# Half of the last tile's first product made from whole float32 operands, in three layouts of the array

## The edit

In the last tile the blocks of the upper half (n = 184 to 191) no longer use the split parts in product 1. They multiply the unsplit float32 x (`x_raw`) by the unsplit float32 weights (`stage2`), which still lie in SBUF. Blocks 184 and 185 use the whole 128x128 array, blocks 186 to 189 two column halves of 64, and blocks 190 and 191 are made together in quarters of 64x64: in the first turn each block takes its own half of the contraction rows, in the second the other half, with a wait for the first turn in between. Product 1 of 191 therefore comes in the place of 190, ahead of product 2 of 187. Splits, ScalarE's and VectorE's work and product 2 stay as they are.

```diff
+        def whole_weights(ft):
+            piece = next(m for m in range(NP) if pieces2[m][1] and pieces2[m][2] <= ft < pieces2[m][3])
+            return staged(STAGE2, stage2, pieces2, piece).rearrange("p (f k c) -> p f k c", k=KT, c=P)[:, ft - pieces2[piece][2], :, :]
+
+        def whole_columns(n):
+
+            ft = n % FT
+            w, x = whole_weights(ft), x_raw[1][:, :].rearrange("p (k n) -> p k n", n=NT)
+            dst = bank[4 + ring(n)]
+            for kt in range(KT):
+                first, final = kt == 0, kt == KT - 1
+                if ft < 10:
+                    last = mm(dst[:, :], w[:, kt, :], x[:, kt, :], start=first, stop=final)
+                else:
+                    for o in range(2):
+                        half = slice(Q2 * o, Q2 * o + Q2)
+                        last = mm(dst[half, :], w[:, kt, half], x[:, kt, :], start=first, stop=final)
+            last.then_inc(h_ready, 1)
+
+        def whole_quarters(n):
+
+            x = x_raw[1][:, :].rearrange("p (k n) -> p k n", n=NT)
+            pe.wait_ge(h_used, before(n + 1) + 1)
+            for turn in range(2):
+                if turn:
+                    pe.wait_ge(quarters_done, 1)
+                for kt in range(KT):
+                    for i in range(2):
+                        rows = slice(Q2 * (i ^ turn), Q2 * (i ^ turn) + Q2)
+                        for o in range(2):
+                            half = slice(Q2 * o, Q2 * o + Q2)
+                            last = mm(bank[4 + ring(n + i)][half, :], whole_weights((n + i) % FT)[rows, kt, half], x[rows, kt, :],
+                                      start=turn == 0 and kt == 0, stop=turn == 1 and kt == KT - 1, skip_group_check=True)
+                last.then_inc(h_ready if turn else quarters_done, 2 if turn else 1)
...
-            if before(n) is not None:
+            if before(n) is not None and n != LAST - 1:
                 pe.wait_ge(h_used, before(n) + 1)
...
+            if t == 2 * TILES - 1 and ft >= FT // 2:
+                if ft < 14:
+                    whole_columns(n)
+                elif ft == 14:
+                    whole_quarters(n)
+                return
```

More of the change, by code:

```diff
@@ L251, in build @@
     w_hi_set, wp_hi_set, w_split = sem("w_hi_set"), sem("wp_hi_set"), sem("w_split")
-    h_ready, h_used = sem("h_ready"), sem("h_used")
+    h_ready, h_used, quarters_done = sem("h_ready"), sem("h_used"), sem("quarters_done")
     act_step, dve_step = sem("act_step"), sem("dve_step")
```

## What the kernel has to compute

```python
def _moe2_ref(x, w_in, w_out) -> np.ndarray:   # x 3072x384, w_in 384x2048, w_out 2048x384
    h = x @ w_in          # product 1
    g = h * np.cos(h)
    return (g @ w_out).astype(np.float32)      # product 2
```

## Baseline

| What | Value |
|---|---|
| Time, median of 3 (lowest to highest) | 996.98 us (996.88 to 997.18) |
| Span of the profiled execution, first to last instruction | 994.6 us |
| TensorE (PE) busy | 953.7 us, 96% of the span |
| VectorE (DVE) busy | 734.0 us, 74% |
| ScalarE (ACT) busy | 517.8 us, 52% |
| GpSimd (POOL) busy | 333.1 us, 33% |
| TensorE's share of the chain that ended last | 80% |
| Granted clock of TensorE from 905 us to the end | 1.00 |

### One profiled run, no edit

How to read it: one execution, slowest core, us unless ns; L and a number is a source line. 1 busy time by engine, 2 the same in 40 slices (tenths; PEclk the granted TensorE clock), 3 DMA queues, 4 the chain that set the end, 5 groups by cost and what they waited for, 6 DMA issues and landing times.

```text
span 994.6 us, 23444 instructions
## 1 busy us (share of the span) xinstructions
PE 953.7 (96%) x9960; PEld 794.5 (80%) x9960; DVE 734.0 (74%) x1132; ACT 517.8 (52%) x854; POOL 333.1 (33%) x417
## 2 busy tenths in 40 slices
PE   3579999999999999999999999999999999999998
PEld 3578878888888888888788888888888888888897
DVE  5977886778687777856746668768778778687775
ACT  5664744563655456444645545545555455554543
POOL 2089748804940791296002793100101001001000
PEclk9669999999999999999999999999999999999999
DMA  9314113102200310111006311000102001010011
GB/s 213 64 36 95 33 51 66 49 17 46 64 9 19 66 49 2 24 29 48 17 4 222 96 32 64 1 1 24 41 1 65 1 11 54 0 31 3 1 33 32
DMA packets 110679, 42.50 MB, mean 43 GB/s; under 512 B 89040, under 2 KB 105936, under 8 KB 110576
## 3 DMA queue, kind: packets, MB, share of 16 engines
q1 hardware_dynamic: 105984, 39.73, 16.1%
q10 hardware_dynamic: 4592, 1.28, 0.7%
HBM read 31.56 MB, written 9.44 MB: 41 GB/s over the span
## 4 chain that ended last, share of the span: by engine, by line
PE 80%; DVE 10%; POOL 5%; issue 2%; ACT 1%; DMA 1%; ACTq 0%; DVEq 0%; POOLq 0%
PE quad L1865 15%; PE bank L1843 8%; PE bank L1844 8%; PE bank L1845 8%; PE quad L1872 8%; PE bank L1865 7%; PE quad L1843 4%; PE quad L1845 4%; PE quad L1844 4%; PE bank L1872 3%; POOL inv L566 3%; DVE blk L1037 2%; POOL blk L563 2%; PE quad L1863 1%; DVE inv L1138 1%
## 5 line engine op out<-in xcount | busy, mean ns | idle before, releaser
L1364 DVE TENSOR_TENSOR g_lo<-tmp,g_hi 128x512 fp32r<-128x512 f32 x192 | 155.4, 810 | 6.6
L1843 PE MATMUL bank<-x_hi,wi_hi 128*128 128x512 f32 x372 | 146.6, 394 | 1.3 <-issue 1.3
L1844 PE MATMUL bank<-x_lo,wi_hi 128*128 128x512 f32 x372 | 145.0, 390 | 0.0
L1845 PE MATMUL bank<-x_hi,wi_lo 128*128 128x512 f32 x372 | 145.0, 390 | 0.0
L1865 PE MATMUL quad<-g_hi,wo_hi 128*128 128x512 f32 x368 | 143.6, 390 | 0.0
L1865 PE MATMUL quad<-g_hi,wo_lo 128*128 128x512 f32 x368 | 143.4, 390 | 0.0
L566 POOL TENSOR_TENSOR inv<-inv,blk 128x31 f32<-128x31 f32 (+15 forms) x155 | 120.2, 776 | 12.1
L1872 PE MATMUL quad<-g_lo,wo_hi 128*128 128x512 f32 x368 | 117.3, 389 | 0.0
L603 POOL TENSOR_TENSOR x_lo<-x_raw,x_hi 128x1536 fp32r<-128x1536 f32 x6 | 23.2, 3859 | 269.2 <-ACT x_hi L635 269.2
L1362 DVE CAST g_hi<-tmp 128x512 fp32r<-128x512 f32 x192 | 98.0, 511 | 20.2 <-PE quad L1872 0.5
L929 ACT ACTIVATE tmp<-bank,consts 128x512 f32<-128x512 f32 x72 | 49.7, 690 | 119.0 <-PE bank L1845 119.0
(11 more groups left out here) (220 smaller groups left out, 1940.5 us busy)
## 6 DMA issues: line engine op xcount, KB each, us to landing
stage<-in_moe_w_in SPq DMA_DIRECT2D x32, 192.0 KB, 3.2
stage<-in_moe_w_out SPq DMA_DIRECT2D x8, 768.0 KB, 5.1
qn<-in_q SPq DMA_DIRECT2D x24, 192.0 KB
x_t<-x_res SPq DMA_DIRECT2D x6, 768.0 KB, 3.4
x_raw<-x_t SPq DMA_DIRECT2D x6, 768.0 KB, 5.0
res_v<-in_v SPq DMA_DIRECT2D x22, 192.0 KB, 3.7
out_x<-res SPq DMA_DIRECT2D x160, 24.0 KB, 1.5
kn<-in_k SPq DMA_DIRECT2D x32, 96.0 KB, 3.1
```

The source lines that it names most:

```text
L1364: nc.vector.tensor_tensor(lo, g, hi.bitcast(FP32), ALU.subtract).then_inc(g_ready, 1)
L1843: mm(dst, wi_hi[:, ft, kt, :], hi[:, kt, :], start=(kt == 0), stop=False)
L1844: mm(dst, wi_hi[:, ft, kt, :], lo[:, kt, :], start=False, stop=False)
L1845: last = mm(dst, wi_lo[:, ft, kt, :], hi[:, kt, :], start=False, stop=(kt == KT - 1))
```

## Measured

Change in run time: +0.71%.

The changed kernel takes 1004.49 us (median of 3, 1003.41 to 1004.78) against 996.98 us. The ratio is 1.0071, with a 95% interval of 1.0051 to 1.009: slower by 7.5 us, somewhere between 5.1 and 9.0. The profiled execution spans 1002.6 us, against 994.6.

The account below looks back on a forecast made before the run. TensorE was taken to bound the last tile, then VectorE: 975.04 + 4.1 (blocks 184 to 189) + 5.8 (quarters) + 0.9 + 8.3 put the last g_lo at 994.1, 6.8 us later. Forecast 1004.0 us, range 1001.0 to 1011.0.

Parts of the forecast that it names:

- What bounds it: Last tile: TensorE's matmuls run without a gap until product 1 of block 191 ends; then the chain runs through VectorE.
- The price of a float32 slice: Product 1 from unsplit operands: four passes, 0.92 us for a slice of 384 where three fp32r matmuls cost 0.69.
- Full overlap of the column halves: Blocks 184 to 189, if halves overlap fully: 2.77 instead of 2.08 us each, together 4.1 us later.
- The quarters: Blocks 190 and 191: six rounds of 0.92, 5.5 us, plus about 0.3 for the wait between turns.
- The tail: After the quarters end at 984.9: 0.9 plus 8.3 us of VectorE work, last g_lo at 994.1 instead of 987.3.
- The way to a faster kernel: Unsplit matmuls: two records of one pass each, 0.46 us a slice, kernel 992.9 us; chance of faster by over 0.2% 0.08.
- The sum: Changed stretch to VectorE's last g_lo: 6.8 us later, with final matmuls and stores following unchanged.

Follow-up runs that it names:

- quarters alone: Only blocks 190 and 191 changed, to quarters, 184 to 189 split as in the kernel before: 1001.28 us, ratio 1.0039; once more 1000.42 us, ratio 1.003.

## Afterwards

### Why the prediction was right

The forecast was 1004.0 us, within 1001.0 to 1011.0; the kernel took 1004.49 us. The mechanism was right, that TensorE bounds the stretch and the unsplit matmuls cost it more; that the number came so close is in part luck: errors of both signs cancel, and 1.3 us of the profiled difference lie outside the changed stretch, in a term that the prediction did not have. Point by point:

**The main cause.** An unsplit float32 product costs TensorE more than the three fp32r products that it replaces, in a stretch where TensorE has no gap. Six matmul records of 512 columns, two for each slice of 384, make a block, and they start 0.43 us apart and take 2.58 us. Nine fp32r matmuls of 0.23 us took 2.08. With all eight blocks on the whole array and nothing else changed, each step from block to block grew from 4.19 to 4.66 us, the stretch from block 184 to the end grew by 3.85 us, and the kernel took 1001.16 us, 0.39% more than before. That is more than half of the 6.66 us by which the changed stretch grew.

**Where the 6.66 us went.** Unsplit operands in the six blocks 184 to 189 make 2.8 us of it (6 times 0.47), the column halves of four of these blocks 1.6, the longer matmuls of blocks 190 and 191 in quarters 1.4 (an estimate: two blocks on the whole array would already have cost 0.9 of this, twice 0.47), and the order with both blocks handed over together 0.8.

**What bounds it: right.** TensorE carried the chain up to product 1 of the last blocks; then ScalarE for 2.0 us and VectorE. What was added to the blocks came out at the end.

**The price of a float32 slice: the right mechanism, a little too high.** The step counted four passes of 512 columns at the 0.23 us of an fp32r matmul, 0.92 us for a slice. It is 0.86 us: the starts of its two records lie 0.43 us apart, which is the time of 1024 columns at the 2.4 GHz of a granted clock of 1.00. That each record is two passes is a reading of this number, not shown by itself. The price of a slice was 7% too high, but its excess over the three fp32r products (0.23 instead of 0.16 us) by nearly half: the six blocks on the whole array would have cost 2.8 us, not 4.1. The prediction had said that with a cheaper pass its sum falls to 5 us. With the measured 2.58 us for a block and 0.86 us for a round its terms give 5.4.

**Full overlap of the column halves: wrong in part, and it hid the error above.** The prediction let a block in halves cost what one on the whole array costs. The two halves do run at once: twelve records take 2.73 us, not 5.2. But a block in halves costs 0.37 us more, a term that the forecast put at nothing. The trace shows where: the block's matmuls take 2.73 us instead of 2.58, and the first two matmuls of the product 2 behind it 0.55 us instead of 0.35. All eight blocks in halves, in the usual order, showed 5.03 us per step at every place and took 1003.26 us, so the 0.37 us belongs to the halves. The Trainium skill, page "TensorEngine Tiling (Array Packing)", section "Key Properties", says that a change of tiling mode, as against a change of tile, drains TensorE; the lost time at the changes into and out of the halves agrees with that, though no run here shows a drain as such. Four such blocks add 1.5 us. With the 2.8 us and about 0.1 us at the first change of layout this gives the 4.43 us measured, against 4.1 forecast: two errors that nearly cancel.

**The quarters: right in size.** Two blocks in six rounds with a wait between the turns were put at 5.8 us and took 5.62. Here too two small errors cancel: twelve records of 0.43 us are 5.2 us where 5.5 was forecast, the wait between the turns took 0.3 as forecast (the second turn starts 2.89 us behind the first, whose six records take 2.58), and about 0.15 us more lies at the changes of layout.

**The tail: right.** The prediction saw that both blocks are handed over only when the quarters end and that VectorE then has all of its work for 189, 190 and 191 before it. It put 9.2 us from the quarters' end to the last g_lo; the user of that g_lo started 8.92 us after it (995.35 - 986.43), against about 6.06 us behind product 1 before (987.37 - 981.31). With quarters alone, the stretch up to that point grew by 2.2 us, the same as in the changed kernel. Of these 2.2 us, 0.8 are the order with its joint handing over: made from the split operands as before, the same order with the same handing over cost 0.77 us. The same order with each block handed over when it was done saved 1.27 us instead. The remaining 1.4 us are the matmuls of the quarters.

**The way to a faster kernel: refuted.** It needed one pass in each of the two records, 0.23 us each; a record takes 0.43.

**The sum.** The prediction's terms give 6.8 us, and the trace shows 6.66 us from block 184 on (4.43 up to block 190's place, 2.21 up to the last g_lo's user, 0.02 behind). The profiled execution was longer by a further 1.34 us ahead of any changed matmul, mostly a stop of 1.19 us of TensorE in an attention job at 219.6 us. The prediction had no such term. Stops of 0.51 and 1.19 us lie at the same place in both profiles of the kernel with quarters alone, and none in the kernel before. What makes them was not found, and that the changed program brings them is not excluded. The measured difference of 7.5 us, with an interval of 5.1 to 9.0, cannot tell 6.7 from 8.

### What to carry to other kernels

Where TensorE has no gap, three fp32r products (0.69 us for 128x128 by 128x512) are cheaper than one unsplit float32 product (0.86 us); float32 needs another reason, such as a split whose cost is on the path. Halves that overlap well still cost more where they alternate with the whole array, 0.37 us a block here. Halves that follow one another without a change were not measured. At the end of a kernel, look at when each block is handed to the next engine, not only at how long its matmuls take: making the last two blocks one after the other from unchanged matmuls and handing them over together cost 0.8 us against the kernel before, and handing over each as it was done turned the same order into a saving of 1.3 us in the trace. Only the handing over differs between the two, and it is worth 2.0 us. By the time the better one was 0.1% faster than before, with an interval that reaches to no gain.

### What the runs showed of the hardware that was not expected

- The granted clock of TensorE can fall in the last microseconds of one execution and stay up in another of the same kernel. In one profile with quarters it was 0.51, the level of 1.2 GHz, from about 990.6 to 994 us. TensorE had run quarters for 5.6 us, whole-array matmuls for 6.5 us, and then stood idle for 0.54 and 1.07 us with three matmuls between. Ten matmuls then started 0.32 us apart instead of 0.17, which cost 1.5 us. A second profile of that kernel, and the changed kernel, had the same idle times within 0.03 us and a clock of 1.00 in these matmuls.
- TensorE can stop in unchanged code for over a microsecond without a recorded wait, and the length differs between executions of one kernel. With quarters alone it stopped at the same matmul for 0.51 us in one profile and for 1.19 us in the other, in an attention job over 700 us ahead of the changed matmuls. The delay was still there at block 184: the three profiles with the quarters reach it at 950.51 to 951.26 us, that of the kernel before at 949.92. Differences of this size are better read from the stretch that was changed than from the total.
